# The opening reordered with a place for each weight piece, products of ones in TensorE's waits, the fold in eight wide products, and joined transpositions in the tile loop

## What was changed

- Each of the 8 weight pieces has its own place in what is later the first expert's slot, instead of six shared places; the w_in pieces, the keys of blocks 0 and 1 and the masks are loaded through ScalarE's DMA queue, the rest through SyncE's.
- On ScalarE and VectorE the order of the opening is another: exponentials ahead of splits, steps of block 1 taken into the opening, one w_in low split on VectorE. The product in waits for w_in piece by piece, and the product out for w_out in the same way.
- The scores of block 2 are computed in the banks of y.
- The fold is done as 8 products of 32 rows by 512 columns, four to the column groups of the array, copied out by ScalarE, and 8 small products with a constant that adds the four parts.
- TensorE runs 30, 10 and 40 products of ones, whose result nobody reads, before scores 0, before scores 1 and before the first transposition.
- In the tile loop both transpositions stand together, after five eighths of the product out.

```diff
@@ -54,7 +54,8 @@
 NEG = -1e30
 SKIP = NTOK + 7 * P
 EARLY = NBLK - 3
-C_ID, C_IOTA, C_PART, C_END = 0, P, P + NTILE, P + NTILE + 1
+GW = 32
+C_ID, C_IOTA, C_PART, C_SEL, C_END = 0, P, P + NTILE, P + NTILE + 1, P + NTILE + 1 + 2 * E
 C_TRI, C_MASK = 0, P
 C_IOTA_BF = C_MASK + POS * KEYS
 C_TOK = C_IOTA_BF + P
...
@@ -149,8 +151,11 @@
         slots = nc.alloc_sbuf_tensor_at("slots_hi_lo_0", [P, 2 * EW], F32R, offset=slot0)
-        wout_t = nc.alloc_sbuf_tensor_at("wout_t", [P, KD * DF], F32, offset=slot0)
-        gate_fold = nc.alloc_sbuf_tensor_at("gate_fold", [P, KF, 2 * E], F32, offset=slot0 + KD * DF * 4)
+        rs = Region(slot0, SLOT)
+        weights = [rs.take(f"weights{c}", [P, CH], F32) for c in range(EW // CH)]
+        wout_t = rs.take("wout_t", [P, KD * DF], F32)
+        fold_parts = rs.take("fold_parts", [P, DF], F32)
+        gate_fold = rs.take("gate_fold", [P, KF, 2 * E], F32)
         slots_b = nc.alloc_sbuf_tensor_at("slots_hi_lo_1", [P, 2 * EW], F32R, offset=slot1)
...
@@ -249,7 +243,10 @@
         y_ps = bank(4)
         y2_ps = [bank(n)[:, 0:YB] for n in (4, 5)]
         y_both = bank(4, 2).rearrange("p (b n) -> p b n", n=BANK)[:, :, 0:YB]
-        fold_ps = bank(5)[:, 0:KF * 2 * E]
+        parts_ps = bank(4, 2)
+        score2_ps = bank(4, 2)
+        warm_ps = bank(3)[:, 0:P]
+        fold_ps = bank(4)[:, 0:KF * 2 * E]
         score_ps = bank(6, 2)
         tot_late_ps = bank(6)[:, NBLK * E:NBLK * E + E]
         first_ps = bank(6)[:, BANK // 2:BANK // 2 + 2 * FIRST]
...
@@ -420,27 +419,21 @@
                 sp.wait_ge(x2_s, b.i + 1)
                 sp.dma_start(x2_dram[bass.ds(b.i * P, P), :], x2[b.par][:, :]).then_inc(store_s[b.par], 16)
-            def load_weights(pieces):
-                for c in pieces:
-                    if c in STAGE_AFTER:
-                        sp.wait_ge(win_lo_s, STAGE_AFTER[c])
-                    sp.dma_start(stage[STAGE[c]][:, :], w_in[:, c * CH:(c + 1) * CH]).then_inc(stage_in[STAGE[c]], 16)
-            load_qk(At(0, 0))
-            sp.dma_start(consts_bf[:, :], const_bf_in).then_inc(mask_in_s, 16)
-            load_qk(At(0, 1))
-            load_weights(range(0, 2))
+            def load_w_out(c):
+                sp.dma_start(weights[c][:, :], w_in[:, c * CH:(c + 1) * CH]).then_inc(weights_s[c], 16)
+            sp.dma_start(q_sb[0][:, :, :].rearrange("p a n -> p (a n)"), q_in[0, :, :]).then_inc(load_s[0], 16)
+            sp.dma_start(q_sb[1][:, :, :].rearrange("p a n -> p (a n)"), q_in[1, :, :]).then_inc(load_s[1], 16)
             sp.dma_start(consts[:, :], const_in).then_inc(const_in_s, 16)
             load_v(At(0, 0))
-            load_weights(range(2, 4))
-            load_v(At(0, 1))
             sp.dma_start(gates_w[:, :], gates_in).then_inc(late_in_s, 16)
             sp.dma_start(g_col[:, :], g_in).then_inc(late_in_s, 16)
-            load_weights(range(4, EW // CH))
+            for c in range(W1C // CH, EW // CH):
+                load_w_out(c)
+            load_v(At(0, 1))
+            load_qk(At(0, 2))
             sp.dma_start(wout_t[:, :], wout_t_in).then_inc(wout_t_s, 16)
-            load_qk(At(0, 2))
             load_v(At(0, 2))
             def step(s):
@@ -449,6 +442,7 @@
                     load_v(s + 2)
                 store(s + -1)
+            step(At(0, 1))
             walk_a(sp, step)
             store(At(0, NBLK - 2))
             store(At(0, NBLK - 1))
@@ -479,11 +473,14 @@
             pool.wait_ge(rstep_s, 4)
-            for c in range(W1C // CH):
-                staged(pool, c)
+            for c in (0, 2, 3):
+                pool.wait_ge(weights_s[c], 16)
                 pool.wait_ge(split_hi, c + 1)
-                nc.gpsimd.tensor_tensor(win_lo[:, c * CH:(c + 1) * CH], stage[STAGE[c]][:, :],
-                                        win_hi[:, c * CH:(c + 1) * CH].bitcast(F32), ALU.subtract).then_inc(win_lo_s, 1)
+                for m in range(2):
+                    at, half = c * CH + m * DM, slice(m * DM, (m + 1) * DM)
+                    last = nc.gpsimd.tensor_tensor(win_lo[:, at:at + DM], weights[c][:, half],
+                                                   win_hi[:, at:at + DM].bitcast(F32), ALU.subtract)
+                last.then_inc(win_lo_s[c], 1)
             def root(b):
@@ -517,9 +514,10 @@
                 nc.gpsimd.tensor_tensor(lo, stage[1][:, :], hi.bitcast(F32), ALU.subtract).then_inc(pool_hi, 1)
                 pool.wait_ge(pool_hi, c * 2 + 2)
-            pool.wait_ge(wout_lo_s, (EW - W1C) // CH)
             root(At(0, 0))
             root(At(0, 1))
+            pool.wait_ge(wout_lo_s, (EW - W1C) // CH)
+            pool.wait_ge(fold_lo_s, 1)
             with pool.Fori(1, 1 + EW // CH // 2) as n:
                 for m in range(2):
                     root(At(n, m))
...
@@ -681,19 +683,37 @@
                 at_least(act, out_ps_s, t.i - 1)
                 nc.scalar.activation(rT_hi[t.par][:, :], turn_ps, ACT.Copy).then_inc(rthi_s, 1)
+            def load_k(b):
+                act.dma_start(k_sb[b][:, :, :, :].rearrange("p a c n -> p (a c n)"), k_in[b, :, :]).then_inc(load_s[b], 16)
+            load_k(0)
+            act.dma_start(consts_bf[:, :], const_bf_in).then_inc(mask_in_s, 16)
+            load_k(1)
+            for c in range(W1C // CH):
+                act.dma_start(weights[c][:, :], w_in[:, c * CH:(c + 1) * CH]).then_inc(weights_s[c], 16)
+            exp_scores(At(0, 0))
             high_weights(range(0, 2))
-            exp_scores(At(0, 0))
-            high_weights(range(2, W1C // CH))
             copy_probsT(At(0, 0))
+            high_weights(range(2, 3))
+            high_x(At(0, 0))
+            high_weights(range(3, 4))
             exp_scores(At(0, 1), prob_start)
-            high_x(At(0, 0))
+            act.wait_ge(late_in_s, 32)
+            high_weights(range(4, 7))
             copy_probsT(At(0, 1))
-            act.wait_ge(late_in_s, 32)
-            high_weights(range(W1C // CH, EW // CH))
             high_x(At(0, 1))
             exp_h(At(0, 0))
+            high_weights(range(7, 8))
             square_u(At(0, 0))
+            high_u(At(0, 0))
+            copy_parts()
+            exp_scores(At(0, 2))
             high_fold()
+            copy_probsT(At(0, 2))
+            exp_h(At(0, 1))
+            high_x(At(0, 2))
+            square_u(At(0, 1))
+            scale_y(At(0, 0))
             walk_a(act, step)
             last = At(0, NBLK - 1)
             high_u(last + -1)
...
@@ -746,25 +766,29 @@
...
+            def low_w_in(c):
+                dve.wait_ge(weights_s[c], 16)
+                dve.wait_ge(split_hi, c + 1)
+                nc.vector.tensor_tensor(win_lo[:, c * CH:(c + 1) * CH], weights[c][:, :],
+                                        win_hi[:, c * CH:(c + 1) * CH].bitcast(F32), ALU.subtract).then_inc(win_lo_s[c], 1)
...
@@ -772,10 +796,17 @@
                 nc.vector.tensor_tensor(
                     pr[:, :, :], ps.rearrange("p (u n) -> p u n", u=NU)[:, :, 0:KEYS],
                     masks[:, bass.ds(b.i % POS, 1), :].to_broadcast([P, NU, KEYS]), ALU.add).then_inc(masked_s, 1)
+            def shift_max(b, pr=prob):
                 dve.wait_ge(masked_s, b.i + 1)
                 nc.vector.tensor_reduce(smax[:, :], pr[:, :, :], AX.X, ALU.max).then_inc(soft_s, 1)
                 dve.wait_ge(soft_s, b.i * 4 + 1)
                 nc.vector.tensor_tensor(pr[:, :, :], pr[:, :, :], wide(smax[:, :], KEYS), ALU.subtract).then_inc(shift_s, 1)
+            def softmax_a(b):
+                add_mask(b)
+                shift_max(b)
             def softmax_b(b, pr=prob):
@@ -963,17 +994,29 @@
             dve.wait_ge(mask_in_s, 16)
             softmax_a(At(0, 0))
+            add_mask(At(0, 1), prob_start, h_ps)
             softmax_b(At(0, 0))
-            softmax_a(At(0, 1), prob_start, h_ps)
+            low_w_in(1)
+            shift_max(At(0, 1), prob_start)
+            low_x(At(0, 0))
             softmax_b(At(0, 1), prob_start)
-            low_x(At(0, 0))
             dve.wait_ge(late_in_s, 32)
-            low_weights()
+            low_w_out(4)
+            low_w_out(5)
             h_max(At(0, 0))
             low_x(At(0, 1))
             solu(At(0, 0))
+            add_mask(At(0, 2), prob, score2_ps)
+            shift_max(At(0, 2))
+            low_u(At(0, 0))
             scale_fold()
+            softmax_b(At(0, 2))
             low_fold()
+            low_w_out(6)
+            low_w_out(7)
+            h_max(At(0, 1))
+            solu(At(0, 1))
+            low_x(At(0, 2))
             walk_a(dve, step)
             last = At(0, NBLK - 1)
             rank_early()
@@ -1132,6 +1175,9 @@
                 if 0 in chunks:
                     pe.wait_ge(xlo_s, b.i + 1)
                     at_least(pe, he_s, b.i)
+                if isinstance(b.i, int) and b.i == 0:
+                    for k in chunks:
+                        pe.wait_ge(win_lo_s[k], 1)
```

(91 more changed lines are left out.)

## What the kernel has to compute

```python
def _attn_ref(q, k, v, mem_k, mem_v):          # B, H, S, D = 4, 8, 768, 64
    for c in range(S // 32):                   # keys c*32-16 .. c*32+40, and mem_k
        scores = (1.0 / np.sqrt(D)) * np.matmul(q_c, k_full.transpose(0, 1, 3, 2))
        a = np.exp(scores - np.max(scores, axis=-1, keepdims=True))
        a = a / (np.sum(a, axis=-1, keepdims=True) + 1e-09)
        out[:, :, c_start:c_end] = np.matmul(a, v_full)

def _moe_ref(x, w_in, w_out, g_ln):            # x [3072, 512], w_in [512, 1024], w_out [1024, 512]
    h = x @ w_in
    e = np.exp(h - np.max(h, axis=-1, keepdims=True))
    solu = h * e / (np.sum(e, axis=-1, keepdims=True) + 1e-09)
    ln = (solu - mean(solu)) / np.sqrt(var(solu) + 1e-06) * g_ln
    return ln @ w_out

def _moe2_ref(x, w_gate, w_output_gate, w1, w2):
    logits = x @ w_gate                        # [3072, 8], expert e = argmax
    out[mask] = gate_w * sigmoid(x @ w_output_gate)[e] * (np.maximum(x[mask] @ w1[e], 0.0) @ w2[e])
```

## Baseline

| | |
|---|---|
| median of 3 runs | 775.51 us (773.63 to 777.45) |
| profiled execution: time, span | 771.23 us, 769.5 us |
| TensorE busy (PE) | 738.9 us, 96% |
| weight loads of TensorE (PEld) | 644.5 us, 84% |
| VectorE, ScalarE, GpSimd busy | 444.2, 303.6, 186.0 us |
| mean granted clock of TensorE | 0.992 of full speed |
| chain that ended last: TensorE's share | 93% |
| block 0's shifted scores ready | 9.39 us |
| block 0's u (input of the product out) ready | 40.57 us |

### One profiled run, no edit

The page is one execution under the profiler, slowest core; times in us unless marked ns, Lnnn a source line. Parts: engine busy times, 40 slices in busy tenths (PEclk is TensorE's granted clock), DMA queues, the critical chain, the costliest instruction groups (busy, mean ns, idle before and its releaser), DMA issues.

```text
span 769.5 us, 16591 instructions
## 1 busy us (share of the span) xinstructions
PE 738.9 (96%) x5512; PEld 644.5 (84%) x5513; DVE 444.2 (58%) x752; ACT 303.6 (39%) x466; POOL 186.0 (24%) x350
## 2 busy tenths in 40 slices
PE   2899999999999999999989999999999999999995
PEld 2799899989898998999878788888888888888884
DVE  4567678877867676767846736323646454544321
ACT  3424434444443444344325435224534444453220
POOL 4102435443321112112220312122121212212121
PEclk9989999999999999999999999999999999999998
DMA  9702442343223212312016444310535261601000
GB/s 290 275 0 71 145 146 97 96 160 127 69 81 124 69 69 89 117 69 69 29 43 236 163 154 152 129 55 23 177 113 205 94 243 54 245 23 46 22 27 21
DMA packets 22922, 84.98 MB, mean 110 GB/s; under 512 B 4078, under 2 KB 4334, under 8 KB 20976
## 3 DMA queue, kind: packets, MB, share of 16 engines
q1 hardware_dynamic: 16944, 67.66, 25.1%
q0 software_dynamic: 5952, 16.98, 7.1%
HBM read 73.74 MB, written 14.09 MB: 114 GB/s over the span
## 4 chain that ended last, share of the span: by engine, by line
PE 93%; DMA 3%; issue 1%; DVE 1%; POOL 1%; SPq 0%; DVEq 0%; ACT 0%; POOLq 0%; ACTq 0%
PE banks L1095 76%; PE banks L1240 3%; PE banks L1126 3%; PE banks L1145 3%; PE banks L1116 3%; PE banks L1108 2%; DMA k_sb<-k_win 2%; PE banks L1217 2%; PE banks L1167 1%; DMA stage<-w_both 1%; POOL win_lo L485 1%; SPq L409 0%; DVE uT_lo L793 0%; DVE he L804 0%; DVEq L395 0%
## 5 line engine op out<-in xcount | busy, mean ns | idle before, releaser
L1095 PE MATMUL banks<-slots_hi_lo,rT_hi 128*128 128x512 f32 x464 | 148.4, 401 | 0.2 <-issue 0.2
L1095 PE MATMUL banks<-slots_hi_lo,xsT_hi 128*128 128x512 f32 x464 | 124.5, 390 | 0.3 <-DVE xsT_lo L957 0.3
L1095 PEld LDWEIGHTS banks<-slots_hi_lo,xsT_hi 128*128 128x128 f32 x464 | 86.8, 188 | 18.6 <-issue 0.7
L1095 PEld LDWEIGHTS banks<-slots_hi_lo,rT_hi 128*128 128x128 f32 x464 | 83.1, 189 | 15.1 <-issue 0.4
L1095 PE MATMUL banks<-slots_hi_lo,rT_lo 128*128 128x512 f32 x232 | 90.8, 391 | 0.0
L556 POOL DMA_INDIRECT out<-ys,rows_out x29 | 30.1, 1039 | 238.5 <-DVE ys L1063 238.5
L1095 PE MATMUL banks<-wout_hi,uT_hi 128*128 128x264 f32 x384 | 82.7, 296 | 2.0 <-DVE uT_lo L793 2.0
L1055 DVE TENSOR_TENSOR slots_hi_lo<-raw_w,slots_hi_lo 128x1024 fp32r<-128x1024 f32 x56 | 65.0, 1223 | 27.5 <-ACT slots_hi_lo L724 27.5
L676 ACT ACTIVATE r_sb<-banks 128x1024 f32<-128x1024 f32 x29 | 29.7, 1026 | 123.9 <-PE banks L1095 123.9
L1095 PE MATMUL banks<-wout_hi,uT_lo 128*128 128x264 f32 x384 | 78.0, 285 | 0.0
L1095 PE MATMUL banks<-wout_lo,uT_hi 128*128 128x264 f32 x384 | 77.9, 284 | 0.0
(11 more groups left out here) (166 smaller groups left out, 1212.2 us busy)
## 6 DMA issues: line engine op xcount, KB each, us to landing
raw_w<-experts SPq DMA_DIRECT2D x14, 2048.0 KB, 7.3
k_sb<-k_win SPq DMA_DIRECT2D x24, 384.0 KB, 3.6
v_sb<-v_win SPq DMA_DIRECT2D x24, 384.0 KB, 4.8
x_rows<-x SPq DMA_DIRECT2D x24, 264.0 KB, 2.1
q_sb<-q_t SPq DMA_DIRECT2D x24, 256.0 KB, 2.7
stage<-experts POOLq DMA_DIRECT2D x8, 512.0 KB, 5.4
stage<-w_both SPq DMA_DIRECT2D x4, 512.0 KB, 7.0
wout_t<-w_out_t SPq DMA_DIRECT2D x1, 2048.0 KB, 13.0
```

The source lines that it names most:

```text
L1095: ins = mm(o, lhs, rhs(part, k, n), start=(k == first and lhs is not None and part == 0 and parts == (0, 1)), stop=(k == final and parts = ...
```

## Forecast, written ahead of the run

The prediction took TensorE to bound the kernel, with 93% of the chain that ended last, and the opening as the place to gain. Its sum was 775.5 - 11.5 (opening) - 2 (tile loop) = 762 us, range 756 to 768.

## Measured

Faster: a run takes 1.2% less time than it did.

| | before | after |
|---|---|---|
| median of the paired runs | 776.48 us (773.63 to 779.37, 4 runs) | 764.27 us (763.44 to 768.11, 4 runs) |
| profiled execution: time, span | 771.23, 769.5 us | 764.68, 763.0 us |
| TensorE busy | 738.9 us, 96% | 740.7 us, 97% |
| mean granted clock | 0.992 | 0.988 |
| block 0's u ready | 40.57 us | 33.69 us |

The recorded ratio is 0.9884, 95% interval 0.9847 to 0.992; the two medians alone would give 0.9843. Against the larger series of the kernel before in the experiments (medians 774.17, 773.21 and 774.07 us) the changed kernel is 9 to 10 us faster. The spans of the two profiled executions differ by 6.5 us; the one of before took 5 us less than its median.

The account below looks back on a forecast made before the run.

Parts of the forecast that it names:

- x sooner: Opening: with the weight splits behind block 0's exponential, probabilities come about 3.5 us earlier, so product in can start sooner.
- a cheaper fold: Opening, TensorE: the gate fold takes 3 us instead of 8.7, as eight wide and eight small products; 5.7 us saved.
- 11.5 in the opening: Opening: product out of block 0 starts at 40 to 41 us instead of 51.98, all opening effects overlapping; 11.5 us gained.
- 2 in the tile loop: Tile loop: joining the turns drops one of two slow first products (0.71 against 0.62 us) in some 27 tiles; 2 us.
- The first product with w_in: Opening, block 0: it starts at about 18.5 us instead of 24.70, since x comes sooner.
- That w_in's last pieces would hold product in 0 until about 24 us: Opening, block 0: GpSimd's low splits, about 3.1 us each, hold the last quarters of product in until about 24 us.
- about 2 us of clock come back: Opening, 40 to 50 us: granted clock 0.66 costs 3.4 us of full speed, of which about 2 should come back.
- The first u: Opening, block 0: u comes near 30 us instead of 40.57.
- the feared 0.5 us per tile: Tile loop, strongest way to the other side: later xs turn makes hidden wait about 0.5 us per tile; 780 us, slower 0.03.
- late loads: Opening, same adverse case: load queues share bandwidth, so w_in's last quarters and transposed w_out arrive late; 780 us, slower 0.03.

Follow-up runs that it names:

- best kernel: Changed kernel with the fold's quarters ahead of product in 1, block 0's exponential ahead of block 1's high x, and 44 more products of ones: 759.8 us, ratio 0.9822.

## Looking back

### Why the prediction was right

The forecast was 762 us with a range of 756 to 768; the kernel took 764.27 us, 12.2 us less than before by medians, 9.0 by the recorded ratio (0.9884 of 776.48) and 9 to 10 against the larger series of before. The direction, the place (the opening, which ends when the first product with w_out starts) and the two means were right: x sooner (attention's output, input of the product with w_in, here "product in") and a cheaper fold (the gates' weights times the transposed w_out). How near the number came is in part luck. My sum takes off 13.5 us (11.5 in the opening, 2 in the tile loop), the two traces show 7.1 and nothing; the medians lie further apart only because the usual execution of before has less clock than the profiled one.

**The main cause is the new fold in the reordered opening.** I had priced the fold at 8.7 us before and 3 after. With the old narrow products put back into the changed kernel, and nothing else, it took 773.38 us, as slow as the kernel before (ratio 0.9995, 0.9975 to 1.0014) and 9.1 us slower than the changed one. The new form takes 2.57 + 1.85 us, the old one 10.81 there. My price left out that the old fold itself brings the clock down. In the trace of before it runs from 35.5 to 44.2 us (length, busy time of PE, PEld, DVE, ACT, POOL, granted clock, DMA share, GB/s):

```profile
36.00:40.00 4.00, 4.00 (x38) 4.00 (x37) 3.25 (x8) 1.53 (x3) 0.00 (x0) 1.00 0.00 0
40.00:42.00 2.00, 2.00 (x15) 2.00 (x15) 0.58 (x1) 1.15 (x2) 0.10 (x1) 0.73 0.00 0
42.00:44.00 2.00, 2.00 (x12) 2.00 (x11) 0.00 (x0) 0.00 (x0) 1.53 (x7) 0.50 0.00 0
44.00:46.00 2.00, 2.00 (x6) 1.61 (x7) 1.44 (x3) 0.31 (x1) 0.28 (x2) 0.50 0.00 0
```

The products behind it run at half speed too. The old fold is 64 passes of 16 columns, each behind a weight load of 128 columns. At full clock a load takes 108 ns (37 in 4.00 us, 36 to 40), at half clock 200 ns (20 in 4.00 us, with the old fold in an early place of the changed kernel). By the Trainium skill, page "TensorE: Matmul & The Clock Gate", section "LDWEIGHTS (loading the stationary operand)", a load takes the columns divided by 1.2 in ns, so 107 ns for 128; the trace agrees at full clock, and at half clock it shows 200. An estimate from these numbers: 64 loads of 108 ns are 6.9 us, so of the 10.81 us some 3.9 are the clock, and the new form, 1.92 + 1.85 us where it runs at full clock, is 3.1 us shorter by its form alone.

**The reordered opening does not stand by itself, and neither does the fold.** The changed kernel with the old fold gains nothing that can be measured; the kernel before with the new fold alone took 770.78 us, 2.4 us less than before (773.21, ratio 0.9964). Together they give 9 to 10. Before, the fold stood where TensorE would have waited about 4 us: product in of block 0 ends at 35.6, and product in of block 1, next behind the fold, needs h*e of block 0 (the product in's result times its exponential), done at 39.45 (u, the input of the product with w_out, is ready at 40.57). Shortening the fold in place uncovers that wait; TensorE waits 1.61 us for the copied quarters there, then 0.82 and 0.51 us for VectorE. In the changed kernel the fold stands behind that wait, on the path: with the old form there, the first product with w_out starts 8.3 us later (53.20 against 44.90). I had added the two as if they were independent, and so got the sum about right for a wrong reason. Which parts of the reordered opening matter, beyond the order of exponential and splits and the products of ones, was not taken apart.

**The first product with w_in** was forecast for 18.5 us and started at 17.70. Block 0's exponential ahead of the first splits of w_in into high and low parts is needed: with it behind them again the changed kernel took 767.4 us. But the same swap in the kernel before changed nothing (773.08, ratio 0.9987, 0.9969 to 1.0004). There the transposition of block 1 stands ahead of product in of block 0, and it still came at 22.94 us (23.13 before): VectorE lost the time beside GpSimd, whose splits run in pieces of 1024 columns (2.82 instead of 0.96 us for each of two instructions). By the Trainium skill, page "SBUF — State Buffer", section "Who interferes with whom", a VectorE instruction with two inputs in SBUF contends with a GpSimd instruction that reads SBUF. The trace agrees: the 2.82 us instructions have two such inputs, and the reductions, with one, kept to 0.95 us beside the same splits. Not every such meeting costs as much: in the kernel before the same instruction, begun at 15.51 us together with a split, took 0.96. The changed kernel cuts the splits to 512 columns and the worst such instruction takes 1.76 us.

**That w_in's last pieces would hold product in 0 until about 24 us** was wrong in its reason. It ran without a gap, with the last split on GpSimd done at 21.8, and ended at 26 us because the clock was at half until about 23.8. With 94 more products of ones in the waits it took 5.7 instead of 8.4 us, and the kernel 761.51 us. My term "about 2 us of clock come back" failed: the slow stretches of before, 24.7 to 27.3 and 41 to 47 us, gave way to 17.7 to 23.8 and 34 to 37 us, about 9 us in all both times.

**The first u** was forecast near 30 us and was ready at 33.69; the first product with w_out was forecast for 40 to 41 and started at 44.90. The opening's gain in the traces is 7.1 us, not 11.5. That the medians still lie 9 to 12 apart is because the profiled execution of before was one of the shortest (771.23 us against a median of 776.48). The longer executions of that kernel are those with less clock: in a series of 23 they go from 770.69 us at a mean granted clock of 0.992 to 777.30 at 0.984. That the old fold is where it is lost is likely, not shown for each: an execution of nearly that kernel (only block 0's exponential moved), profiled at 775.08 us, had 10.96 us of fold in place of 8.69 and half clock until about 51. And with only the new fold in the kernel before, 12 executions spread over 3.0 us (769.64 to 772.67), where the kernel before spread over 6.3 in the same series.

**The tile loop**, forecast at 2 us, gives nothing that can be told: 773.42 us with that part alone in the kernel before (ratio 0.9992, 0.9975 to 1.001) and 764.15 with it undone in the changed one. I counted the slow first product that disappears and not the 0.08 us more that the first group of transpositions takes when a second group follows: both forms cost 1.32 us per tile. The later transposition of x made nothing wait, so the feared 0.5 us per tile did not come, and neither did late loads: the transposed w_out, issued at 7.6 us, landed 23.0 us later, and the quarters started at 36.12.

### What to carry to other kernels

A product with few moving columns costs its weight load, and here TensorE's clock fell during a row of them and stayed down for the products behind; put the small operand on the weight side and stream the wide one (10.81 us became 4.4). A shorter step pays only if its place is on the path: before pricing one, ask what its engine would wait for if it were gone. And when waits in an opening are closed, look where the slow clock goes next: here work, real or of ones, moved into one to three short waits was worth 2 to 4.5 us more by medians, for a best kernel of 759.8 us.

### What the runs showed of the hardware

- A weight load of 128 columns took 108 ns at full clock and 200 ns at half clock, back to back, so the clock slows the loads as well as the products.
- TensorE was recorded 100% busy in the old fold, and its granted clock fell from 1.00 to 0.50 within it: what it did before the fall was weight loads of 128 columns with 16-column passes, back to back. With the wide quarters (1.92 us) in the same place it stayed at 1.00, in the kernel before and in the changed one with the fold moved ahead of product in of block 1.
- With waits of 1.2 and 1.5 us filled with products of ones the clock was 1.00 through the 5.7 us of product in 0, in two traces; with the waits open it was 0.50 to 0.54 from 18 to 24 us. But in one trace of the changed kernel with the old fold the same waits were open and product in 0 ran at full clock, so an open wait of this length did not always bring the fall.
- The granted clock reads 1.00 in the first 28 us of the kernel before, where the transposition of block 0 took 1.91 us; at full clock it took 1.08. There the lengths of the instructions tell the clock, and the recorded figure does not.
